# The state update of a linear attention kernel: eight matmuls of one head, or four of a pair of heads

### What does this kernel compute?

```python
# r, k, v: (4, 8, 768, 48) float32; w (decay), u: (8, 48)
for t in range(S):
    cur = np.einsum('bhd,bhe->bhde', u[None] * kt, vt)
    y[:, :, t] = np.einsum('bhd,bhde->bhe', rt, state + cur)
    state = w[None, :, :, None] * state + np.einsum('bhd,bhe->bhde', kt, vt)
# x = y as (3072, 384)
h = x @ w_in                                  # (3072, 2048), w_in 384 x 2048
g = np.where(h >= 1, h, np.where(h <= -1, 0, (h + 1) ** 2 / 4))
x = g @ w_out                                 # (3072, 384)
# then a top-1 mixture of 8 experts: relu(x @ w1[e]) @ w2[e], gated by a softmax
```

### What does the change do?

The loop over the 8 heads in `update` becomes a loop over the 4 pairs of heads. Each matmul takes a pair's 128 columns of the scaled k (2 heads x 64, zeros included) as the stationary operand, and the pair's 96 columns of v as the moving one, and writes 128 rows by 96 columns. The blocks of one head's k by the other head's v are computed too; they land where `w_step` is 0. Nothing else is changed.

```diff
-                    for h in range(H):
-                        at, cols = h % 2 * DP, slice(h * D, (h + 1) * D)
-                        last = pe.matmul(state_bank(it)[at:at + D, cols], a.ks[:, h, 0:D], v[:, h, :], start=True, stop=True)
+                    for pr in range(NPAIR):
+                        cols = slice(pr * 2 * D, (pr + 1) * 2 * D)
+                        last = pe.matmul(state_bank(it)[:, cols], flat(a.ks[:, 2 * pr:2 * pr + 2]), flat(v)[:, cols],
+                                         start=True, stop=True)
                     raises(last, "u_done")
```

### What does the profiler show before the change?

One profiled execution on the slowest core, in us unless ns is written; L12 is line 12 of the kernel. 1 busy time (PEld: TensorE's weight loads), 2 busy tenths in 40 slices (PEclk: granted clock), 3 DMA queues, 4 the chain that ended last, 5 costly groups with the idle time before them and its releaser, 6 DMA issues. The chain is left out here.

```text
span 761.6 us, 13154 instructions
## 1 busy us (share of the span) xinstructions
PE 715.6 (94%) x5107; PEld 598.7 (79%) x5108; DVE 406.8 (53%) x687; ACT 311.2 (41%) x545; POOL 118.4 (16%) x149
## 2 busy tenths in 40 slices
PE   5799999999999999999999999997099999999995
PEld 4578777888888888878888888885088999998995
DVE  6787877755666566756565555452553222323221
ACT  3476665544454445434454446444241212112120
POOL 6310012222211122222222100000520000000000
PEclk9999999999999999999999999999599999999998
DMA  8793121111121111011010001001530120202011
GB/s 151 196 238 72 32 53 46 28 32 32 32 74 32 32 33 60 17 30 33 11 42 2 1 2 41 1 1 43 172 120 36 48 84 1 83 1 83 22 60 41
DMA packets 88317, 40.37 MB, mean 53 GB/s; under 512 B 77112, under 2 KB 84928, under 8 KB 88256
## 3 DMA queue, kind: packets, MB, share of 16 engines
q1 hardware_dynamic: 86400, 34.61, 18.0%
q10 hardware_dynamic: 1856, 4.93, 1.7%
HBM read 30.10 MB, written 9.44 MB: 52 GB/s over the span
## 5 line engine op out<-in xcount | busy, mean ns | idle before, releaser
L945 PE MATMUL x_ps<-g_p,wout_hi 128*128 128x512 f32 x576 | 182.7, 398 | 0.2 <-DVE g_p L726 0.2
L963 PE MATMUL h_ps<-x0T,win_hi 128*128 128x512 f32 x576 | 179.2, 392 | 2.2 <-DVE x0T L654 2.2
L509 ACT ACTIVATE above<-h_ps,minus_one 128x512 f32<-128x512 f32 x96 | 65.9, 686 | 168.1 <-DVE mid L739 167.6
L963 PEld LDWEIGHTS h_ps<-x0T,win_hi 128*128 128x128 f32 x576 | 108.1, 189 | 25.2 <-DVE x0T L654 2.5
L945 PEld LDWEIGHTS x_ps<-g_p,wout_hi 128*128 128x128 f32 x576 | 104.5, 188 | 23.0 <-issue 1.4
L1502 PE MATMUL ch_ps<-x_p,w_p 128*128 128x512 f32 x432 | 107.9, 397 | 11.8 <-DVE w_p L1568 11.8
L739 DVE TENSOR_SCALAR mid<-h_ps 128x512 f32<-128x512 f32 x96 | 66.3, 690 | 95.4 <-PE h_ps L963 95.1
L963 PE MATMUL h_ps<-x0T,win_lo 128*128 128x512 f32 x288 | 112.8, 392 | 0.0
L945 PE MATMUL x_ps<-g_p,wout_lo 128*128 128x512 f32 x288 | 112.5, 391 | 0.0
L748 DVE TENSOR_TENSOR mid<-mid,above 128x512 f32<-128x512 f32 x96 | 70.7, 736 | 71.2 <-ACT mid L510 71.2
L1491 PE MATMUL cy_ps<-w_p,h_p 128*128 128x384 f32 x576 | 107.7, 336 | 0.0
(11 more groups left out here) (214 smaller groups left out, 601.9 us busy)
## 6 DMA issues: line engine op xcount, KB each, us to landing
xr<-xT_scratch SPq DMA_DIRECT2D x8, 768.0 KB, 5.0
rkv<-in_v SPq DMA_DIRECT2D x24, 192.0 KB, 2.9
xT_scratch<-xbuf ACTq DMA_DIRECT2D x6, 768.0 KB, 3.3
out<-acc SPq DMA_DIRECT2D x12, 384.0 KB, 2.4
rkv<-in_r SPq DMA_DIRECT2D x20, 192.0 KB, 3.4
rkv<-in_k SPq DMA_DIRECT2D x20, 192.0 KB, 3.4
win_raw<-in_moe_w_in SPq DMA_DIRECT2D x48, 64.0 KB, 3.3
wout_raw<-in_moe_w_out SPq DMA_DIRECT2D x4, 768.0 KB, 5.9
```

What stands on the lines that cost most here:

```text
L509: raises(act.activation(above[:, f % 2], h_ps[f % 2][:, :], ACT.Relu, bias=minus_one[:, :]), "over")
L945: last = pe.matmul(x_ps[kk][:, :], (wout_hi, wout_lo)[a][:, f, cols], g_p[:, at % NG, b], start=(f == 0 and n == 0), stop=(f == NF1 - 1 an ...
L963: last = pe.matmul(h_ps[f % 2][:, :], (win_hi, win_lo)[a][:, f // QF, kk, cols], x0T[:, c % 2, b, kk], start=(kk == 0 and n == 0), stop=(k ...
```

### What were the times without the change?

| | before |
|---|---|
| time, median of 3 | 763.74 us (763.7 to 765.32) |
| the profiled execution | 763.74 us, span 761.6 us |
| TensorE matmul busy | 715.6 us (94%), 5107 instructions |
| VectorE busy | 406.8 us (53%) |
| ScalarE busy | 311.2 us (41%) |
| GpSimd busy | 118.4 us (16%) |
| mean granted clock | 0.978 |

### What did the forecast say?

The prediction took TensorE to bound the kernel where the change acts. Eighteen updates at 0.13 us more each add 2.3 us, giving a forecast of 766.0 us, range 763.3 to 768.4, with 0.68 for slower by over 0.2%.

### What happened to the run time?

New time over old: 1.0061, so slower.

The kernel after takes 768.81 us, the median of 4 runs (768.74 to 770.08); before, 764.3 us beside them. The ratio is 1.0061, with a 95% interval of 1.0046 to 1.0078: slower by 0.6%.

What follows compares the result with a forecast made beforehand.

Steps and rivals of the forecast that it cites:

- TensorE is the bound there: Stretch from 120 to 200 us: TensorE busy 80.00 of 80.00 us, so longer updates land on the end nearly one for one.
- A full-width instruction goes by its moving columns: 106 ns of the transposes times 96 over 128, 80 ns; eight take 0.64 us: In each update: eight wide instructions priced by moving columns from the transposes, 0.64 us, 0.15 more than now.
- The term: Each update: net 0.12 to 0.15 us longer, after perhaps 0.03 back from the array's shape change; 0.13 used in the sum.
- twice as wide on both sides: In each update: 8 instructions replace 16, each twice as wide in stationary and moving columns; moving columns summed stay 768.
- The short instructions overlap on the two halves, and the change gives this up: In each update: old instructions took under 40 ns, so even and odd heads' halves partly overlapped; the change ends this.
- Sixteen updates in the saturated loop, and two more at its head: Updates 2 to 19 pay 0.13 us each, 2.3 us; updates 0 and 1 sit where TensorE waits for VectorE.
- the forecast's count of 18: Updates expected to pay: sixteen in the saturated loop plus updates 2 and 3, 18 times 0.13 us.
- Not slower, if the cost is one per instruction: Rival, each update: eight instructions about 0.42 us, not 0.49; 762.4 us. Chances: faster by over 0.2% 0.07, within 0.2% 0.25.
- some of the wider load shows: Top of the range, 768.4 us: each wide update instruction also shows some of its wider weight load.

### Why the forecast had the right side and missed the size

**The main cause of the slower time.** In the pair form each matmul instruction waits for the load of its 128 stationary columns of float32, which takes 112 ns, while its 96 moving columns need only 83. In the form by heads the loads of 48 columns went to the two halves of the array in turn, and two of them took 45 ns together. An update so takes 0.91 us instead of 0.49. With the moving operand halved to 48 columns the update stayed at 0.91 us, in steps of 112 ns; with the stationary operand cut to 112 columns the steps went to 98 ns and the update to 0.81 us, and the time came out at 766.8 us where it had been 768.8. The load records show the same price: the first two loads of an update start 108 ns apart for 128 columns, 95 for 112, 55 for 64, and 108 also under 48 moving columns. Sixteen updates at 0.42 us more are 6.7 us. About 1.6 us of it vanish in waits and 0.3 come back in the first matmuls behind the updates. What is left, 4.8 us, and 0.3 from the two updates at the loop's head make 5.1 us; the medians lie 4.5 us apart (764.3 to 768.81), and the interval of the ratio allows 3.5 to 6.0.

**"TensorE is the bound there": right.** From 120 to 200 us it is busy 80.00 of 80.00 us before and after, and what an update took longer there came out at the end.

**"A full-width instruction goes by its moving columns: 106 ns of the transposes times 96 over 128, 80 ns; eight take 0.64 us": this step failed.** It priced the moving side and put the load of the stationary columns at nothing. The price of the moving side was right: with 64 stationary columns under the same 96 moving ones the step was 82.5 ns. But the load of 128 stationary columns takes 112 ns, and the longer side sets the step: 8 x 112 is 0.89 us, and with the ends the 0.91 us of the trace. The term was 0.13 us an update and measured 0.42. The prediction also called the new instructions twice as wide on both sides. The stationary side goes from 48 to 128 columns, 2.7 times, zeros included, and its sum over an update from 768 to 1024.

The transposes could not show this price, although their 106 ns lie close to it. The record of a transpose's load of 128 columns is 141 ns long, that of a matmul's 188 to 192, and the first two loads start 61 ns apart instead of 108. So the 109 ns from one transpose to the next (106 in the mean of the eight, ends included) are those of its moving columns, as the forecast had read them. The load's price stood elsewhere in the trace of the kernel before: the first two loads of the second dense product, behind an update, start 108 ns apart.

The Trainium skill, page "TensorE: Matmul & The Clock Gate", section "LDWEIGHTS (loading the stationary operand)", says that a load takes its columns over 1.2, in ns, whatever the rows: 107 ns for 128 columns and 93 for 112. The traces agree within 5%, with steps of 112 and 98 ns. By that line, as an estimate, eight full-width instructions would have been put at 0.85 us instead of 0.64.

**"The short instructions overlap on the two halves, and the change gives this up": right, and larger than said.** With the same eight products ordered so that most neighbours share a half, the update took 0.71 us instead of 0.49. So at least 0.22 us of the 0.42 are the lost alternation. That order still let the halves run side by side where the even heads end and the odd ones begin; without any overlap its steps of 45 ns would add up to about 0.85 us, an estimate. By it about 0.35 of the 0.42 us are the lost alternation. Only 0.07 are left for the wider form itself: its steps add up to 0.18 us more (8 x 112 against 16 x 45 ns), and its ends cost 0.11 less. No run had a narrow form without any overlap.

**"Sixteen updates in the saturated loop, and two more at its head": too many.** The loop is not saturated ahead of 120 us, where the weights of the dense layer are still being split on the other engines: TensorE was idle for 2.55 us from 36 to 120 us before and for 0.71 us after. With only the later sixteen updates in pairs, the way from the first matmul of the dense layer to its end grew by 4.8 us and not by 6.7. With only the first four in pairs, updates 2 and 3 together took 0.80 us longer, and TensorE reached the next tile's output 0.3 us later, counted from their start; its wait for VectorE there shrank from 1.53 to 1.10 us. That kernel took 763.42 us against 764.8, but with a higher clock at its start, so the time doesn't price these two updates. The forecast had the row for the stretch from 120 us in hand and let it stand for the whole loop. This error and the one of the price have opposite signs: with the true price and the forecast's count of 18 the sum would have been 7.5 us, 3 too many.

**"Not slower, if the cost is one per instruction": didn't happen, as forecast.** Eight instructions took longer than sixteen, and each one's price followed its stationary columns: 112, 98, and 82.5 ns for 128, 112 and 64 of them, the last being the moving side's. The 0.42 us that this rival gave eight instructions follow from no row; at the 31 ns of the old ones they would have been 0.25 us.

**The range.** 768.4 as its top meant "some of the wider load shows". All of it showed.

**The granted clock at the start** blurs a single comparison, and the forecast had no term for it. From 32 to 36 us the profiled execution before was granted 0.59, mostly the lower level, and the one after 1.00, and the first block of the dense layer took 3.70 us (31.32 to 35.02) in the one and 2.18 us (30.79 to 32.97) in the other. So the two spans, 761.6 and 765.2 us, lie 3.6 us apart, and the timed medians 4.5. The clock differs between executions of one kernel: with updates 4 to 19 in pairs, eight executions took about 769.3 us at a mean clock of 0.977 to 0.979 and two took 766.6 us at 0.981.

### What carries over to other kernels?

Before you merge small float32 matmuls into wide ones, look at two sides of an instruction in each form: the stationary columns to be loaded and the moving columns. The longer side sets its step. Here both were 48 before; merged, with the padding, they were 128 and 96. Look too at whether the small ones alternate between halves of the array, since neighbours on different halves run side by side. A row with as many stationary as moving columns can't tell by its steps which side it prices. Look at the records of its weight loads, and for a second row with another ratio, before you scale it; a transpose's load is no measure of a matmul's.

### What did the runs show of the hardware that was not expected?

- The step of a float32 matmul with its own stationary operand, at the full granted clock: 112 ns with 128 stationary columns, for 48 and for 96 moving ones; 98 ns with 112 stationary and 96 moving ones; 82.5 ns with 64 stationary and 96 moving. Load and matmul overlap even on the full array; the longer of the two is seen.
- A transpose of 128 by 128 takes a step of 109 ns, about what a matmul with 128 stationary columns takes, but by its other side: its load record is 141 ns long against 188 to 192, and its first two loads start 61 ns apart against 108.
- 48 by 48 on one half of the array: 45 ns a step. With neighbours on alternating halves two take 45 ns together, so the halves work side by side, loads included.
- Changing the shape costs at the ends: the first step of the pair form was 186 ns behind the scores, whose operands have 48 rows, and 82 ns behind a matmul of the full array (at updates 2 and 3). The step from 48- or 64-column tiles to the full array 139 to 176 ns, from 112- or 128-column ones 44 to 98 ns. An estimate by steady steps alone is short by 0.02 us (128 columns) to 0.15 us (64 columns) for one update.
